# Thresholded attention and two MLPs on one core: order of down and up groups, early order of ScalarE and VectorE, idle matmuls, and a 64-row contraction

**Profile.** One profiled execution on the slowest core, in us unless ns is written; L12 is line 12 of the kernel. 1 busy time (PEld: TensorE's weight loads), 2 busy tenths in 40 slices (PEclk: granted clock), 3 DMA queues, 4 the chain that ended last, 5 costly groups with the idle time before them and its releaser, 6 DMA issues.

```text
span 1122.9 us, 19626 instructions
## 1 busy us (share of the span) xinstructions
PE 1093.1 (97%) x7718; PEld 996.7 (89%) x7718; DVE 667.7 (59%) x1239; ACT 704.3 (63%) x939; POOL 263.3 (23%) x446
## 2 busy tenths in 40 slices
PE   7799999999999999999999999999999999999998
PEld 6577888898899999999988999998989998898997
DVE  5977777667767676777675434773544435254333
ACT  4788877767777677777775222584664447465453
POOL 3657753333334333343330000000000000000000
PEclk9999999999999999999999999999999999999999
DMA  4654442232223322332320105310000000000000
GB/s 123 180 160 144 129 126 78 65 94 76 83 89 87 90 81 65 92 109 69 90 74 13 41 19 186 125 57 29 29 29 1 29 28 29 29 29 29 1 29 28
DMA packets 61179, 80.43 MB, mean 72 GB/s; under 512 B 6560, under 2 KB 46496, under 8 KB 61088
## 3 DMA queue, kind: packets, MB, share of 16 engines
q1 hardware_dynamic: 61088, 79.19, 23.1%
HBM read 65.54 MB, written 13.63 MB: 71 GB/s over the span
## 4 chain that ended last, share of the span: by engine, by line
PE 87%; ACT 5%; DVE 4%; issue 2%; POOL 1%; DMA 0%; SPq 0%; ACTq 0%; DVEq 0%; POOLq 0%
PE ps_s L714 18%; PE ps_r L599 16%; PE ps_r L619 14%; PE ps_r L737 12%; PE ps_t L477 7%; PE ps_t L737 6%; PE ps_s L459 5%; PE ps_t L493 5%; PE ps_t L619 4%; ACT e_buf L503 1%; DVE e_buf L534 1%; PE ps_t L599 1%; PE ps_t L496 1%; DVE neg_max L527 1%; ACT e_buf L510 1%
## 5 line engine op out<-in xcount | busy, mean ns | idle before, releaser
L534 DVE SCALAR_TENSOR_TENSOR e_buf<-ps_s,neg_thr,e_buf 128x576 f32<-128x576 f32 x144 | 117.6, 817 | 88.7 <-ACT e_buf L503 82.7
L599 PE MATMUL ps_r<-x_hi,wi_lo 128*128 128x256 f32 x544 | 157.8, 290 | 1.2 <-DVE x_lo L672 1.2
L599 PE MATMUL ps_r<-x_lo,wi_hi 128*128 128x256 f32 x544 | 153.6, 282 | 0.0
L599 PE MATMUL ps_r<-x_hi,wi_hi 128*128 128x256 f32 x544 | 153.5, 282 | 0.0
L781 DVE COPY hidden<-ps_s 128x768 f32<-128x768 f32 x48 | 45.8, 957 | 164.8 <-PE ps_s L714 164.8
L515 ACT COPY pt<-ps_t 128x640 f32<-128x640 f32 x144 | 100.1, 695 | 62.5 <-PE ps_t L477 60.4
L810 ACT ACTIVATE m_lo_raw<-m_lo_raw 128x1536 f32<-128x1536 f32 x24 | 35.7, 1488 | 163.8 <-DVE m_lo_raw L788 163.8
L619 PE MATMUL ps_r<-g_hi,wo_lo 128*128 128x256 f32 x464 | 135.4, 292 | 0.0
L477 PE MATMUL ps_t<-ident,e_buf 128*128 128x128 f32 x720 | 117.3, 281 | 17.3 <-ACT pt L515 9.9
L565 POOL TENSOR_SCALAR neg_thr<-neg_max,tau_sb 128x1 f32<-128x1 f32 x144 | 70.1, 487 | 265.7 <-DVE neg_max L527 265.7
L619 PE MATMUL ps_r<-g_lo,wo_hi 128*128 128x256 f32 x464 | 130.9, 282 | 0.0
(11 more groups left out here) (103 smaller groups left out, 2682.9 us busy)
## 6 DMA issues: line engine op xcount, KB each, us to landing
k_ll_raw<-in_k SPq DMA_DIRECT2D x64, 288.0 KB, 2.8
v_raw<-in_v SPq DMA_DIRECT2D x64, 160.0 KB, 2.7
wi_lo_raw<-in_moe_w_in SPq DMA_DIRECT2D x16, 512.0 KB, 4.1
wo_lo_raw<-in_moe_w_out SPq DMA_DIRECT2D x16, 512.0 KB, 4.0
q_raw<-in_q SPq DMA_DIRECT2D x32, 192.0 KB, 3.1
x_scratch<-y_acc SPq DMA_DIRECT2D x9, 512.0 KB, 3.4
x_lo_raw<-x_scratch SPq DMA_DIRECT2D x6, 768.0 KB, 4.7
out_rows<-rows_out SPq DMA_DIRECT2D x18, 256.0 KB, 2.1
```

What stands on the lines that cost most here:

```text
L534: dve.scalar_tensor_tensor(out=e, in0=scores(n), scalar=neg_thr[:, c], in1=e, op0=ALU.is_le, op1=ALU.mult, accum_out=row_sum[:, c]).then_i ...
L599: mm = pe.matmul(bank[:, part * CH:(part + 1) * CH], wi[w][:, k, f * P:(f + 1) * P], x[:, k, :], start=t == 0, stop=t == 3 * KT - 1)
```

**Old kernel.**

- median of 3 runs: 1125.61 us (1124.7 to 1125.64)
- profiled execution: 1124.7 us, span 1122.9 us
- busy: PE, ACT, DVE, POOL: 1093.1, 704.3, 667.7, 263.3 us
- granted TensorE clock: 1.00 in every stretch
- PE busy from 20 to 40 us, 40 to 60 us: 15.34, 14.03 of 20 us
- PE busy from 60 to 80 us, 80 to 100 us: 18.37, 18.52 of 20 us
- PE busy from 660 to 900 us: 240.00 of 240 us

**Reference program.**

```python
# q, k, v: (4, 8, 576, 64) f32; tau = 0.02
scores = (1 / 8) * q @ k^T
thresh = max(scores, -1) - tau
scores = where(scores >= thresh, scores, -1e9)
attn = exp(scores - max(scores, -1)); attn /= attn.sum(-1) + 1e-9
x = (attn @ v)                       # heads side by side: 2304 tokens x 512
h = x @ w_in;   x = (h * sigmoid(1.702 * h)) @ w_out            # first MLP, 512 -> 2048 -> 512
h = x @ w_in2;  out = (h * tanh(log1p(exp(h)))) @ w_out2        # second MLP, 512 -> 2048 -> 512
```

**Patch.** There are four parts. In `pe_pv` the last key tile is contracted over its 64 rows of keys and no longer over all 128. Two idle matmuls are added to each of the steps 5 to 17 of TensorE. In the second MLP the first `pe_up2` of a chunk comes ahead of `pe_down2(g - 2)`, as in the other groups, and no longer behind it. In steps 17 and 18 ScalarE and VectorE get another order: ScalarE's normalization and exp go ahead of the copies of the transposed tile, of the pv half and of the rounding of x, and VectorE's maximum of step 18 goes ahead of its sum of the pv halves.

```diff
@@ pe_pv
-                mm = pe.matmul(bank[sides[side], c], v[:, NJ - 1, :], moving[:, NJ - 1, c], start=False, stop=True)
+                mm = pe.matmul(bank[sides[side], c], v[0:D, NJ - 1, :], moving[0:D, NJ - 1, c], start=False, stop=True)
@@ tensor queue
-                    if n < 5:
-                        pe_idle(pe, 6 if n == 0 else 3)
+                    pe_idle(pe, 6 if n == 0 else 3 if n < 5 else 2)
                     continue
...
             for g in range(1, GROUPS2):
-                if g % NG == 0:
-                    pe_down2(pe, g - 2)
                 pe_up2(pe, g)
-                if g >= 2 and g % NG != 0:
+                if g >= 2:
                     pe_down2(pe, g - 2)
@@ scalar queue, n < FRONT + 3
-                    if n == FRONT + 1:
-                        act_p_hi(act, n - 2)
-                    if n == FRONT + 2:
-                        act_pv(act, GROUP_AT[n - 3])
-                        act_x_hi_first(act, X_HI_FIRST[n])
                     if n - 1 >= FRONT:
                         act_norm(act, n - 1)
                     if n >= 0:
                         act_exp(act, n)
-                    if 2 <= n != FRONT + 1:
+                    if 2 <= n < FRONT + 2:
                         act_p_hi(act, n - 2)
-                    if n < FRONT + 2 and n - 3 in GROUP_AT:
+                    if n - 3 in GROUP_AT:
                         act_pv(act, GROUP_AT[n - 3])
-                    if n < FRONT + 2 and n in X_HI_FIRST:
+                    if n in X_HI_FIRST:
                         act_x_hi_first(act, X_HI_FIRST[n])
+                    if n == FRONT + 2:
+                        act_p_hi(act, n - 2)
@@ vector queue
-                if n == FRONT + 2:
-                    dve_pv(dve, H - 1)
                 if 0 <= n < N:
                     dve_max(dve, n)
-                if n == FRONT + 2:
-                    dve_x_lo_first(dve, KT - 1)
-                if n - 4 in GROUP_AT and GROUP_AT[n - 4] < H - 1:
-                    dve_pv(dve, GROUP_AT[n - 4])
+                for late in (1, 0):
+                    g = GROUP_AT.get(n - 3 - late)
+                    if g is not None and g < H and (g < H - 1) == (late == 1):
+                        dve_pv(dve, g)
...
-                if X_HI_FIRST.get(n - 1, KT - 1) < KT - 1:
-                    dve_x_lo_first(dve, X_HI_FIRST[n - 1])
+                for late in (1, 0):
+                    if n - late in X_HI_FIRST and (X_HI_FIRST[n - late] < KT - 1) == (late == 1):
+                        dve_x_lo_first(dve, X_HI_FIRST[n - late])
```

**Effect.** Slower: a run takes 1.0% more time than it did.

The changed kernel takes 1136.93 us (median; 1136.31 to 1137.47) against 1125.62 us: 11.3 us more, a ratio of 1.0102 with a 95% interval of 1.0085 to 1.0119. The profiled execution has a span of 1134.6 us against 1122.9 us, and in these two traces the granted clock is 1.00 in every stretch. The profiled execution of the kernel before is its fastest of four (1124.70 us; the other three took 1125.61 to 1125.79); what sets them apart is shown with the last experiment.

The account below looks back on a forecast made before the run. TensorE, busy without a break from 660 us, was taken as the bound, so gaps there add to the end. 3.0 + 1.0 + 0.5 = 4.5 us slower gave 1130.1 us, range 1127.3 to 1133.5 us.

Parts of the forecast that it names:

- the other terms of the forecast: Second MLP chunk starts 3.0 us, start of the first MLP 1.0 us, idle matmuls 0.5 us, all slower.
- the term set to zero: Last key tile of each pv product over 64 rows: same columns, so 0; 0.39 us a group as bound.
- the third, that of the idle matmuls: Early TensorE steps: 0.6 us a step, mostly absorbed by waits on ScalarE's copy; 0.5 us slower in all, no clock gain.
- Up before down: Second MLP chunk starts: `pe_up2` waits 0.6 us for the new low part, at five starts 3.0 us slower.
- The passage: Steps 17 and 18: first MLP's first half piece starts about 1.6 us later, partly taken up again, counted 1.0 us.

Follow-up runs that it names:

- the last experiment: Kernel before with only the ScalarE and VectorE order of steps 17 and 18 and the idle matmuls of steps 5 to 17 changed: 1126.55 us against 1125.42 us.

**Why the prediction was wrong.**

**The main cause is the 64-row contraction, which the prediction counted as 0.** Contracting the last key tile over 64 rows, with nothing else changed, took the kernel from 1125.73 to 1132.33 us: 6.6 of the 11.3 us. The forecast was 1130.1 us and at most 1133.5; the measured time is 1136.93 us. The kernel with the whole change except for the 64 rows took 1130.59 us, 4.9 us over before where the other terms of the forecast made 4.5. So the term set to zero carried the miss. That the other terms came out so near is in part luck: two of them were too small by 1.0 and 0.8 us, and the third, that of the idle matmuls, most likely had the wrong sign.

**The step that failed.** The prediction said: the columns of the 64-row matmuls are the same as before, so count 0, and the 0.39 us that the last tile's matmuls take in a product is the bound on what can change. The 0.15 us that was lost in a product lies inside that bound, which over 64 products is 25 us and so gave no reason for a zero. The prediction looked at the two matmuls by themselves and priced only a gain. What changed is the shape of the array's piece between neighbours: 128 rows by 64 columns, then 64 by 64, then 128 by 128. Before, the weights of the last tile were loaded 0.21 us ahead of their matmul, under the running ones; after, the loader was idle for 0.39 us and load and matmul started together. That cost 0.10 us ahead of the pair and 0.05 us between its first and its last record, in each of the 56 products with v beside the first MLP. The way back to the 128-row transposes cost nothing more, since the shape changed there before too (0.20 us from the last record in both kernels). 56 x 0.15 = 8.4 us, less 1.6 us of waits for VectorE that became shorter in exchange, is 6.8 us.

**Why it is the change of shape and not the 64-row matmul.** Keeping the two 64-row matmuls apart, with 128-row ones between them, leaves their number the same and adds changes of shape. The kernel then took 1156.97 us, while the same order with 128 rows throughout took 1127.48 us: 0.60 us a product and not the 0.15 us of the pair. The starts of the records account for it. Where the kernel after has one change more than before (128 rows to 64), this order has three more (to 64, back to 128, to 64 again); the last return, ahead of the transposes, was there before. Each step to 64 rows costs 0.10 us ahead of it and 0.05 us inside, as in the kernel after. The return in the middle takes 0.20 us where short records of one shape follow each other in 0.10 to 0.11, and the 128-row records behind it lose 0.05 us. That is some 0.45 us, an estimate from these starts. The other 0.15 us we put down to the single 64-row matmul between two changes, which has nothing to run beside it: alone it took 0.36 us, and a pair, whose two matmuls start 7 ns apart in the two halves of the columns, took 0.37 us.

The Trainium skill, in TensorEngine Tiling (Array Packing), Key Properties, says that "Changing tiling mode (not just tile) drains the TensorE". These traces agree: the idle of 0.39 us in the loads of weights stands where the shape changes to 64 rows, and is gone where those rows stay at 128. In TensorE: Matmul & The Clock Gate, LDWEIGHTS (loading the stationary operand), the Trainium skill says that the time of a weight load goes by its columns, not its rows. These traces agree on the rows (131 ns over 64 rows against 137 ns over 128) and do not show the columns: the f32 load of 128 columns for the transposes took 140 ns, that of 64 columns 137. The length of the load is not what was lost here; its place ahead of the matmul is.

**Up before down: right in mechanism, a quarter too small.** The prediction said that the first `pe_up2` of a chunk, moved ahead of a `pe_down2`, would wait 0.6 us for the low part of its input (x_lo) at five chunk starts, 3.0 us. Alone, this order took the kernel from 1125.42 to 1129.67 us, and it lengthened the second MLP by 4.0 us. The wait is 0.65 us at each of the five starts (3.25 us): one `pe_down2` of 8.2 us does not cover the load, the rounding and the subtraction of the next input, which end 8.8 us after the `pe_up2` before, and two covered them. The subtraction stands behind the gate's last one in VectorE's queue, which ends 0.4 us after the rounded input is ready (913.07 and 912.66 us). The other 0.8 us is 0.16 us a chunk: `pe_up2` after a wait takes 8.43 instead of 8.35 us, and down and up groups alternate where two of a kind stood together. Nothing gave it back, as was forecast.

**The passage: right in mechanism, but not taken up again.** In steps 17 and 18, where the first MLP starts, the prediction put a normalization and an exp ahead of the copy that x_lo needs, 1.6 us, and gave 0.6 us of it back later, so that it counted 1.0. With this order and the idle matmuls alone the first MLP began 1.7 us later, and 550 us further on the delay was still 1.8 us: a TensorE busy 18.4 of 20 us did not catch up. In the medians the two parts cost 1.1 us, most likely since the idle matmuls gave some of it back.

**The idle matmuls: no cost, and most likely a gain of 1.2 to 1.4 us, in place of a cost of 0.5.** They took up waiting time: the wait for ScalarE's copy fell from 1.25 to 0.17 us, and the scores of step 16 began within 0.01 us of where they did. The prediction also said that they gain nothing, because the granted clock was 1.00 already. That was so in the one profiled execution. In 21 of 28 timed executions of the kernel before the mean clock was 0.997 or 0.998, and they took 1.2 to 1.4 us longer (medians, in the two groups timed together) than the 7 at 0.999 or 1.000. In three of the five traces of kernels without the added idle matmuls the clock was at 0.50 for 3.4 us, beginning between 50.9 and 52.0 us; in all 20 executions of kernels with them it was 1.000. The idle matmuls are the one part of the change that acts ahead of that place, but no run has them alone.

The 64 rows alone, the order in the second MLP alone and the last two parts together make 6.6 + 4.25 + 1.1 = 12.0 us against 11.3 us for all of them, a difference within the intervals of the ratios.

**What to carry to other kernels.**

Leaving out rows of zeros from a contraction did not shorten the matmuls here, and it lengthened the stream: look at the shape column of the matmuls before and behind it, and at whether PEld starts ahead of PE. If one short tile sits among full ones, pad it to their shape. To gather all matmuls of the other shape, so that there is one change, was not tried here beyond the pair. One profiled execution at a clock of 1.00 does not show that the timed ones had it: look at the clock of each. Where an engine has no idle time, find for each block of its work what latency that block covers; here one block of 8.2 us was too short for a chain of 8.8 us, and two were enough.

**What was not expected of the hardware.**

- A step from 128 to 64 rows cost 0.15 us in a product (0.10 ahead of the 64-row matmuls, 0.05 between their first and last records), and the way back cost nothing more where the shape changed there before. With three changes more it was 0.60 us a product over the same order at 128 rows.
- Between two changes of shape one 64-row f32 matmul of 128 columns took as long as two (0.36 and 0.37 us), since the two went side by side, 7 ns apart.
- Twenty-six idle matmuls, on an engine that waited 8.7 us between 20 and 60 us, moved the starts of its later work up to step 16 by no more than 0.03 us (27.74 for 27.76, 33.09 for 33.12, 48.45 for 48.46 us), and in all 20 executions with them the granted clock was 1.000, against 10 of 50 without them.
